# Five split buffers and splits three steps ahead in the first block of a delta rule with two MLPs

**Profiler page.** One profiled execution on the slowest core, in us unless ns is written; L12 is line 12 of the kernel. 1 busy time (PEld: TensorE's weight loads), 2 busy tenths in 40 slices (PEclk: granted clock), 3 DMA queues, 4 the chain that ended last, 5 costly groups with the idle time before them and its releaser, 6 DMA issues.

```text
span 1044.7 us, 21867 instructions
## 1 busy us (share of the span) xinstructions
PE 995.3 (95%) x8922; PEld 798.1 (76%) x8922; DVE 670.9 (64%) x1584; ACT 454.2 (43%) x678; POOL 75.0 (7%) x40
## 2 busy tenths in 40 slices
PE   5488899899999999999999999999999999999998
PEld 4375677668688878778878778888868887888887
DVE  7966699545678754668753669854559764454433
ACT  5143664553364543355443355353345354332422
POOL 5022101351000020000020000020000000000000
PEclk9689999999999999999999999999999999999999
DMA  8008586667766654867554856565757565477663
GB/s 243 0 11 236 180 263 221 227 203 199 237 180 169 189 159 125 243 165 191 169 161 135 229 165 192 168 173 138 194 155 191 156 188 159 130 226 196 189 194 102
DMA packets 79554, 184.06 MB, mean 176 GB/s; under 512 B 9056, under 2 KB 26464, under 8 KB 79456
## 3 DMA queue, kind: packets, MB, share of 16 engines
q1 hardware_dynamic: 79456, 182.68, 60.5%
HBM read 152.76 MB, written 29.88 MB: 175 GB/s over the span
## 4 chain that ended last, share of the span: by engine, by line
PE 86%; DVE 8%; ACT 3%; issue 2%; POOL 1%; DMA 0%; ACTq 0%; SPq 0%; DVEq 0%
PE y_ps L1069 35%; PE h_ps L1053 35%; PE slot L905 4%; PE slot L1013 3%; PE slot L967 2%; PE slot L982 1%; PE slot L992 1%; PE y_ps L893 1%; POOL w_hl L515 1%; DVE lanes L738 1%; DVE g_sb L814 1%; PE slot L958 1%; DVE inv_lane L744 1%; DVE gq L695 1%; PE slot L1023 1%
## 5 line engine op out<-in xcount | busy, mean ns | idle before, releaser
L1053 PE MATMUL h_ps<-x_hi,w_hl 128*128 128x512 f32 x1152 | 361.0, 397 | 12.9 <-POOL w_hl L515 7.1
L1069 PE MATMUL y_ps<-g_hi,w_hl 128*128 128x512 f32 x1152 | 366.0, 399 | 0.0
L1053 PEld LDWEIGHTS h_ps<-x_hi,w_hl 128*128 128x128 f32 x1152 | 211.4, 188 | 68.8 <-POOL w_hl L515 9.8
L606 ACT CAST g_hi<-g_sb 128x512 fp32r<-128x512 f32 x192 | 119.2, 621 | 316.4 <-DVE g_sb L814 160.2
L1069 PEld LDWEIGHTS y_ps<-g_hi,w_hl 128*128 128x128 f32 x1152 | 210.5, 188 | 50.1 <-issue 6.0
L1069 PE MATMUL y_ps<-g_lo,w_hl 128*128 128x512 f32 x576 | 225.4, 391 | 0.0
L1053 PE MATMUL h_ps<-x_lo,w_hl 128*128 128x512 f32 x576 | 222.0, 392 | 0.0
L828 DVE TENSOR_TENSOR g_lo<-g_sb,g_hi 128x512 fp32r<-128x512 f32 x192 | 132.8, 692 | 84.8 <-ACT g_hi L606 84.0
L819 DVE TENSOR_TENSOR g_sb<-h_ps,e_sb 128x512 f32<-128x512 f32 x96 | 66.2, 690 | 105.3 <-ACT e_sb L601 103.9
L1069 PEld LDWEIGHTS y_ps<-g_lo,w_hl 128*128 128x128 f32 x576 | 108.2, 188 | 24.0
L1053 PEld LDWEIGHTS h_ps<-x_lo,w_hl 128*128 128x128 f32 x576 | 108.2, 188 | 23.3
(11 more groups left out here) (109 smaller groups left out, 772.7 us busy)
## 6 DMA issues: line engine op xcount, KB each, us to landing
w_hl<-w_parts SPq DMA_DIRECT2D x320, 384.0 KB, 3.4
w_parts<-w_hl SPq DMA_DIRECT2D x32, 768.0 KB, 4.5
w_raw<-w_in SPq DMA_DIRECT2D x32, 192.0 KB, 4.4
w_raw<-w_out SPq DMA_DIRECT2D x32, 192.0 KB, 4.4
k_sb<-k_tok SPq DMA_DIRECT2D x6, 768.0 KB, 6.1
kq_t<-q_t SPq DMA_DIRECT2D x12, 384.0 KB, 6.3
v_sb<-v_tok SPq DMA_DIRECT2D x6, 768.0 KB, 7.7
y_out<-out_sb SPq DMA_DIRECT2D x18, 256.0 KB, 3.8
```

The costliest lines, as they stand in the source:

```text
L606: nc.scalar.copy(g_hi[:, g_buffer(s), :], g_sb[:]).then_inc(g_hi_ready, 1)
L1053: last = nc.tensor.matmul(h_ps[s % 2][:], w_hl[:, 0, ring, w, c * P:(c + 1) * P], x[:, m, c, :], start=(c, n) == order[0], stop=(c, n) == ...
L1069: last = nc.tensor.matmul(y_ps[c][:], w_hl[:, 1, ring, w, cols], g[:, g_buffer(s), :], start=f == 0 and n == 0, stop=f == FC - 1 and n == 2)
```

**Starting point.**

- time, median of 3 runs: 1045.44 us (1045.18 to 1047.53)
- profiled execution: 1046.38 us, span 1044.7 us
- TensorE matmul busy: 995.3 us, 95% of the span
- VectorE / ScalarE / GpSimd busy: 670.9 / 454.2 / 75.0 us
- low part on GpSimd (L515), 20 times: 1879 ns each
- `roots` on GpSimd (L510), 5 times: 5431 ns each

**Task.**

```
k_n = k / (norm(k) + 1e-6)
for t in range(S):
    y[t] = q[t] @ state
    state = state + beta[t] * outer(k_n[t], v[t] - k_n[t] @ state)
x = y.reshape(B * S, H * D)
h = x @ w_in1;  x = where(h > 0, h, exp(min(h, 0)) - 1) @ w_out1
h = x @ w_in2;  y = (h / (1 + exp(-1.702 * h))) @ w_out2
```

**Modification.** Block 0's split buffers become five, and the split, its cast and its store run three steps ahead instead of two. VectorE subtracts the low parts of chunks 7 to 22 instead of 7 to 18, GpSimd the rest. In step 14 and 15, where layer 1 ends, the casts and subtractions of the weights come behind the copies that make the parts of the second layer's x. The load of the raw weights of chunk s + 4 is issued before the store of chunk s instead of after the one ahead of it. The inverse's transposition and its product with beta go in steps 18 and 19, and its four placings in steps 19 and 20, one on ScalarE and one on VectorE in each step, instead of all four in step 19. `sq` lies in `out_sb` now.

```diff
...
 TOK = B * P
 STEPS = 2 * FC
-RAW_RING, SPLIT_RING = 4, 4
-AHEAD = 2
-LOW_BY_DVE = range(7, 19)
+RAW_RING, SPLIT_RING = 4, 5
+AHEAD = 3
+LOW_BY_DVE = range(7, 23)
+LATE_LOW = {FC - 2: [], FC - 1: [FC - 2 + AHEAD, FC - 1 + AHEAD]}
 GELU_SCALE = 1.702
...
     at[FC - 1] = at[FC - 1][:RESID_BEFORE] + at[FC - 1][-2:-1] + at[FC - 1][RESID_BEFORE:-2] + at[FC - 1][-1:]
     at[18] = [("inverse", 0)]
-    at[19] = [("place", n) for n in range(SUBS)]
+    at[19] = [("inverse", 1), ("place", 0), ("place", 1)]
+    at[20] = [("place", 2), ("place", 3)]
...
-PLACED_BY_ACT = 2
+def rows_placed(who, it):
+    by_act = (SUBS - 1,) if it == 0 else (1, SUBS - 1)
+    return [r for r in range(SUBS) if (r in by_act) == (who == "act")]
+def rows_placed_before(who, it):
+    return sum(len(rows_placed(who, n)) for n in range(it))
...
     return (s % FC + s // FC) % G_RING
+def ring_of(s, it):
+    return (it * STEPS + s) % SPLIT_RING
+def loads_to_ring(s, it):
+    at = it * STEPS + s
+    return sum(n % SPLIT_RING == at % SPLIT_RING for n in range(STEPS, at + 1))
...
                 low_done(sp, s)
+                if s + RAW_RING < STEPS:
+                    load_weights(s + RAW_RING)
                 sp.dma_start(w_parts[s, :, :, :, :], w_hl[:, :, s % SPLIT_RING, :, :].bitcast(F32)).then_inc(
                     w_stored[s % SPLIT_RING], 16)
             def load_parts(which, s, it):
-                ring = s % SPLIT_RING
+                ring = ring_of(s, it)
                 if which == 0:
                     sp.wait_ge(h_ready, it * STEPS + s - SPLIT_RING + 1)
                 else:
                     sp.wait_ge(y_done, CREDIT + it * STEPS + s - SPLIT_RING + 1)
-                if isinstance(it, int) and it == 1 and s < SPLIT_RING:
-                    sp.wait_ge(w_stored[ring], 16 * (STEPS // SPLIT_RING))
+                if it == 1 and s < SPLIT_RING:
+                    sp.wait_ge(w_stored[ring], 16 * ((STEPS - 1 - ring) // SPLIT_RING + 1))
+                if it == 1:
+                    sp.wait_ge(w_stored[s % SPLIT_RING], 16 * (s // SPLIT_RING + 1))
                 sp.dma_start(w_hl[:, which, ring, :, :].bitcast(F32), w_parts[s, :, which, :, :]).then_inc(
...
                     if s == 3 and not (isinstance(it, int) and it == 0):
                         store_out(it - 1)
-                    if first:
-                        if s + RAW_RING < STEPS:
-                            low_done(sp, s)
-                            load_weights(s + RAW_RING)
-                        if s + AHEAD < STEPS:
-                            store_parts(s + AHEAD)
+                    if first and s + AHEAD < STEPS:
+                        store_parts(s + AHEAD)
                     for which, ahead in ((0, s + SPLIT_RING), (1, s + SPLIT_RING - 2)):
...
                     rows = slice(SUB * i, SUB * i + SUB)
                     act.wait_ge(inv_src_ready, it + 1)
-                    if i < (PLACED_BY_ACT if it else 1):
+                    if i in rows_placed("act", it):
                         nc.scalar.copy(tinv_t[rows, :, rows],
-                                       inv_src[rows, :, :].rearrange("p t h -> p h t")).then_inc(tinv_ready, 1)
+                                       inv_src[rows, :, :].rearrange("p t h -> p h t")).then_inc(tinv_ready["act"], 1)
                 if stage == "solve":
...
                 act.wait_ge(k_in, it * 16 + 16)
                 since(act, n2_ready, it)
-                nc.scalar.activation(sq[:], k_sb[:], ACT.Square).then_inc(sq_ready, 1)
+                if it >= 3:
+                    act.wait_ge(out_done, CREDIT + (it - 2) * DC * 16)
+                nc.scalar.activation(sq, k_sb[:], ACT.Square).then_inc(sq_ready, 1)
...
                         attention(stage, i, it + 1)
                     g_high(s, it)
-                    if isinstance(it, int) and it == 0 and s + AHEAD < STEPS:
+                    if it == 0 and s + AHEAD < STEPS and s != FC - 1:
                         split_high(s + AHEAD)
...
                             layer_done(act, 0, c, it)
                             nc.scalar.copy(x_hi[:, 1, c, :], y_ps[c][:]).then_inc(x2_hi_ready, 1)
+                        if it == 0:
+                            split_high(s + AHEAD)
...
                             rest = inv_lane[:, js, k + 1:]
                             part_done[n] = link(nc.vector.tensor_tensor(rest, rest, runs[n], ALU.add))
-                if stage == "inverse":
+                if (stage, i) == ("inverse", 0):
                     linked(VCHAIN - 1, it)
                     assert count[0] == VCHAIN - 1, count
                     link(nc.vector.transpose(inv_src, inv_lane[:].rearrange("p j t -> p t j")))
+                if (stage, i) == ("inverse", 1):
                     linked(VCHAIN, it)
                     nc.vector.tensor_tensor(inv_src, inv_src, beta_sb[:].unsqueeze(1).to_broadcast([P, SUB, HEADS]),
                                             ALU.mult).then_inc(inv_src_ready, 1)
-                if stage == "place" and (i >= PLACED_BY_ACT if it else i >= 1):
+                if stage == "place" and i in rows_placed("dve", it):
                     rows = slice(SUB * i, SUB * i + SUB)
                     dve.wait_ge(inv_src_ready, it + 1)
                     nc.vector.tensor_copy(tinv_t[rows, :, rows],
-                                          inv_src[rows, :, :].rearrange("p t h -> p h t")).then_inc(tinv_ready, 1)
+                                          inv_src[rows, :, :].rearrange("p t h -> p h t")).then_inc(tinv_ready["dve"], 1)
                 if stage == "resid":
...
                     nc.vector.tensor_tensor(g_lo[:, g_buffer(s), :], g_sb[:], g_hi[:, g_buffer(s), :].bitcast(F32),
                                             ALU.subtract).then_inc(g_lo_ready, 1)
-                    if isinstance(it, int) and it == 0 and s + AHEAD in LOW_BY_DVE:
+                    if it == 0 and s not in LATE_LOW and s + AHEAD in LOW_BY_DVE:
                         split_low(s + AHEAD)
...
                             nc.vector.tensor_tensor(x_lo[:, 1, c, :], y_ps[c][:], x_hi[:, 1, c, :].bitcast(F32),
                                                     ALU.subtract).then_inc(x2_ready, 1)
+                        if it == 0:
+                            for n in LATE_LOW[s]:
+                                split_low(n)
                         if left >= 1:
...
                     r, batches = i
-                    pe.wait_ge(tinv_ready, (it + 1) * SUBS)
+                    who = next(who for who in ("act", "dve") if r in rows_placed(who, it))
+                    pe.wait_ge(tinv_ready[who], rows_placed_before(who, it) + rows_placed(who, it).index(r) + 1)
                     if it == 0:
...
             def first_product(s, it):
-                m, ring = s // FC, s % SPLIT_RING
+                m, ring = s // FC, ring_of(s, it)
                 if isinstance(it, int) and it == 0:
                     low_done(pe, s)
                 else:
-                    pe.wait_ge(w_parts_in[0][ring], (it - 1) * (STEPS // SPLIT_RING * 16) + (s // SPLIT_RING + 1) * 16)
+                    pe.wait_ge(w_parts_in[0][ring], 16 * loads_to_ring(s, it))
                 since(pe, g_ready, CREDIT + it * STEPS + s - 1)
...
```

More of the change, by code:

```diff
@@ L124, in make_first_block @@
     read += [("lanes", n) for n in range(3)] + [("clear", n) for n in range(SUBS)]
-    read += [("columns", r) for r in column_groups(23)] + [("inverse", 0)] + [("place", n) for n in range(SUBS)]
+    read += [("columns", r) for r in column_groups(23)] + [("inverse", n) for n in range(2)] + [("place", n) for n in range(SUBS)]
     read += [("solve", (0, first)), ("solve", (0, second)), ("sums", 1), ("gramQ", 0)]
@@ L294, in delta_rule_and_two_mlps @@
         betal_sb = sb("betal_sb", [P, SUB])
-        sq = sb("sq", [P, HEADS, D])
         n2 = sb("n2", [P, HEADS])
@@ L316, in delta_rule_and_two_mlps @@
         out_sb = sb("out_sb", [P, DC, TOK])
+        sq = out_sb[:].rearrange("p c t -> p (c t)").rearrange("p (h d) -> p h d", d=D)
         slot = [ctx.enter_context(nc.psum_tensor(f"slot{i}", [P, 512], F32)) for i in range(BANKS)]
@@ L333, in delta_rule_and_two_mlps @@
         vchain = sem("vchain")
-        inv_src_ready, tinv_ready = sem("inv_src_ready"), sem("tinv_ready")
+        inv_src_ready = sem("inv_src_ready")
+        tinv_ready = {"act": sem("tinv_ready_act"), "dve": sem("tinv_ready_dve")}
         xhi_ready = sem("xhi_ready")
@@ L670, in norms @@
                     dve.wait_ge(sq_ready, it + 1)
-                    nc.vector.reduce_sum(n2[:], sq[:], axis=AX.X).then_inc(n2_ready, 1)
+                    nc.vector.reduce_sum(n2[:], sq, axis=AX.X).then_inc(n2_ready, 1)
                 if stage == "reciprocals":
@@ L1059, in second_product @@
             def second_product(s, it):
-                f, ring = s % FC, s % SPLIT_RING
+                f, ring = s % FC, ring_of(s, it)
```

(2 more changed lines are left out.)

**Predicted.** TensorE, full in steady blocks, was taken to stand 12.2 us in block 0 for late-split weights. Gains of 2.2 + 5.6 less 0.7 gave 7.1 us, so 1038.3 us, range 1034.5 to 1042.0.

**Outcome.** The kernel now needs 0.9% less time.

The changed kernel takes 1036.80 us (median of 5 runs, 1035.33 to 1037.15), against 1045.52 us beside it: 8.7 us less, ratio 0.991 with a 95% interval of 0.9896 to 0.9924. All reading by steps therefore starts at the first activation of block 0. The experiments ran beside the kernel before as well, and their ratios are to that one (its medians there were 1045.47 and 1046.17 us).

A forecast was written before the change was run, and what follows sets the result against it.

The forecast's parts named there:

- Stands behind GpSimd: Block 0, about 80 to 240 us: TensorE waits 7.1 us for low parts behind GpSimd; 5.6 us counted as gain.
- Charge for the four subtractions that VectorE takes over: Block 0: last subtractions GpSimd gives up reach VectorE, busy 9.22 us of ten; about 2.9 us more work.
- Stands behind VectorE: Block 0: TensorE waits 5.1 us for low parts; 2.2 us counted, VectorE having little free from 120 to 150 us.
- VectorE's 1.2 us of idle: VectorE's idle in the first and last ten us of 120 to 150 us, 0.37 + 0.87 us, counted as gain.
- Inverse and placing over two steps: Block 0: two steps long now, they shorten the 1.82 us stand before 189.56 us; no own term in the sum.
- Later start: Third cast ahead of block 0's own attention delays it by at most its length; 0.7 us taken off, an estimate.

**Why the prediction was right, and which of its terms were not.**

The prediction was 1038.3 us, faster by 7.1 us, and 1036.8 us were measured, faster by 8.7. It said that TensorE in block 0 stands, that is idles, for weights that are split too late, and that splitting three steps ahead removes these stands. That is the main cause, shown both ways. With the splits put back to two steps ahead, and everything else of the change kept, the kernel took 1044.5 us and 7.7 of the 8.7 us were gone. With the fifth buffer, the three steps and their earlier raw loads alone, block 0's steps took 178.4 us instead of 185.5, against 177.1 us with the whole change. Everything but the distance is worth about 1 us without it: the kernel with two steps ahead had the fifth buffer, the earlier raw loads and all the reordering, and was 1.0 us (95% interval 0.2 to 2.2) faster than the kernel before. Whether three steps would pay with four buffers, or with the raw loads where they were, was not run.

The total came within 1.5 us, and that is partly luck: the main term was counted low, one charge did not come at all, and one gain came out at another place and by another part of the change than was said. In what follows a step is read from the start of its activation on ScalarE to the start of the next one; steps 0 to 33 are block 0's MLPs and the first step behind them.

- *Stands behind GpSimd, counted as 5.6 of 7.1 us.* The mechanism was right, the size somewhat low. From step 1 to 2 and in steps 16 to 33, where all these stands lie, 1.03 + 1.51 + 3.32 + 0.96 = 6.8 us came back. One stand behind VectorE, 0.86 us at 174.05 us, lies there too, so between 5.9 and 6.8 us belong to this term. Nearly half is one place: from step 25 to 26 it took 9.76 us before and 6.44 after. Before, a 5.4 us power instruction in GpSimd's queue stood in front of a subtraction that TensorE waited for, and with the splits back at two steps ahead the distance was 9.72 us again. A step more of distance took this rare long instruction off the path.
- *Charge for the four subtractions that VectorE takes over, 1.5 us inside that term.* The prediction speaks of 2.9 us of work, which is three subtractions and not four (3.8 us), and does not say how 1.5 us come of it. It did not come as a loss. With the placing in one step, steps 16 to 25 took 41.5 us whether VectorE had those four or not. In the kernel before, a pair of VectorE instructions beside GpSimd's subtraction took 1.94 us in place of some 0.3; that fits, since VectorE was held up there while GpSimd had the work.
- *Stands behind VectorE, counted as 2.2 of 5.1 us between 120 and 150 us.* This term failed in place. Only 4.2 of the 5.1 us lie in that stretch. VectorE's queue takes over, as was said, but wholly: steps 2 to 15 take 69.2 us before and after. To count VectorE's 1.2 us of idle as gain was wrong, since 0.9 us of it were waits for ScalarE. The stands shrank all the same, and TensorE ran further ahead of VectorE: the first product of step 15 began 6.2 us earlier than before (150.84 against 157.03 us), the activation of step 14 only 3.9 us (151.99 against 155.89). Nothing ends sooner by such a lead of 2.3 us until the layer ends and the queue is drained. There 1.54 us came out, from step 15 to 16. It took both the distance and the new order of the work at that place, where the casts and subtractions of weights come behind the copies that make the second layer's x: with them in front again that distance was 9.92 us in place of 8.65, and with the new order but two steps ahead it was 10.25, as long as before (10.19). The prediction gave this reordering no term.
- *Inverse and placing over two steps, said to shorten the stand of 1.82 us there.* No net effect: with the placing in one step block 0's steps took 177.14 us against 177.13. The stand stayed at 1.93 us, now behind the activation.
- *Later start, 0.7 us, because three steps ahead put a third cast before block 0's own attention.* The cast was as long as that: at 8.5 us ScalarE took 2.28 us for three casts and 1.55 for two. The path did not see it. The kernel with two steps ahead, which has two casts, had its first activation at 75.24 us, the one with seven subtractions on GpSimd, which has three, at 75.26, both with a granted clock of 1.00 from 50 to 75 us.

The first activation came 2.9 us earlier in the changed kernel's trace than in the one before (74.70 against 77.62 us), for which the prediction had no term. The kernel with the fifth buffer and three steps alone keeps the wait for all rows of the inverse, and in its trace, at a clock of 1.00 from 50 to 75 us, the first activation came at 75.94 us; before, the mean clock there was 0.86. So about 1.7 of the 2.9 us came with the clock. The three traces at that full clock whose attention waits for single rows began 0.7 to 1.2 us earlier still (74.70 to 75.26 us). In the times little of it is seen: with the wait for all rows back the kernel took 1037.3 us, half a microsecond more, and the medians leave 8.7 - 8.3 = 0.4 us for all that comes ahead of the steps.

**What to carry to other kernels.**

A wait names what ended last, not what it is worth: before a removed stand is counted, look at the pace of the engine that would be next (here by the distance of one instruction per step, which repeats to some hundredths of a microsecond from trace to trace) and at the place where the lead is cashed in. Prepare data one step further ahead than the mean calls for when the queue that prepares it also holds a rare long instruction. Moving work to an idle GpSimd is not free for a full VectorE (with seven subtractions moved the kernel took 1039.2 us in place of 1036.8); look at how long VectorE's instructions last beside it.

**What the runs showed of the hardware.**

GpSimd held VectorE up: with GpSimd's subtraction running since 121.20 us, a copy on VectorE that takes 0.69 us without it took 2.33 us. The Trainium skill, SBUF — State Buffer, section "Who interferes with whom", says that VectorE in a two-port mode, which a copy can enter, and GpSimd need the same pair of SBUF ports, and that the one that issues first has the pair for its whole instruction while the other is blocked. The trace agrees for these two: the copy ended at 123.71 us, 0.55 us after GpSimd's subtraction at 123.16. The kernel before shows such a delay between a subtraction on GpSimd and a pair of small products on VectorE, whose neighbours of like size took 0.28 to 0.34 us:

```profile
177.12 1.86 POOL L515 TENSOR_TENSOR w_hl<-w_raw,w_hl 128x768 fp32r<-128x768 f32 x1 [64.50 <-ACT w_hl L592]
...
177.22 1.94 DVE L738 TENSOR_TENSOR lanes<-inv_lane,lanes 128x42 f32<-128x42 f32 x2
```

The long power instruction did not do this. In the changed kernel a subtraction with two SBUF inputs on VectorE took its usual 0.69 us in the midst of it (it ran from 204.72 to 210.15 us), and 1.30 us beside the GpSimd subtraction behind it. The same section of the Trainium skill says that a VectorE instruction with two SBUF inputs contends with a GpSimd instruction that reads SBUF. The power instruction reads two SBUF tiles, so the trace does not agree for it:

```profile
206.83 0.69 DVE L857 TENSOR_TENSOR g_lo<-g_sb,g_hi 128x512 fp32r<-128x512 f32 x1 [0.69 <-ACT g_hi L631]
...
211.21 1.30 DVE L857 TENSOR_TENSOR g_lo<-g_sb,g_hi 128x512 fp32r<-128x512 f32 x1 [0.68 <-ACT g_hi L631]
```

TensorE's granted clock also fell to half (1.2 of 2.4 GHz) for parts of the stretch from 50 to 65 us in some executions and not in others: from 55 to 60 us its mean was 0.50 in the kernel before, 0.53, 0.66 and 0.72 in three of the others, and 1.00 in the changed kernel. It also fell between 82 and 90 us (mean 0.66 from 85 to 90) in the kernel with the splits put back to two steps ahead, after TensorE had been busy 2.27 of 5 us from 80 on. The kernel before had been busy 2.15 of 5 us at the answering place (82 to 87 us) and kept its clock at 1.00, so what made the difference is not settled here. First activations in the traces of these kernels lie up to 2.9 us apart, which is why the steps were compared from there.
